# Attention scores head by head on quarters of the matrix array, in place of keys laid out in a block diagonal

## What was changed

Each head is multiplied by itself: its 64 dimensions are 64 rows of the array (partitions 0 to 63 or 64 to 127), and its queries are taken 64 tokens at a time, which are 64 columns. So four products of 64x64 with 72 moving columns cover the four quarters of the array. A chunk has 16 of them (4 pairs, 2 halves of the tokens, 2 heads) in place of 4 (8 for a cut chunk). `halves(n, c)` gives the two halves, each with its batch, so that a cut chunk has no more products than a full one. A bank now holds the four first heads or the four second heads of the pairs, and both banks end with the last pair; `scores(n, c)` makes both groups. The pooled keys are used where DVE writes them: `k_sum` has two slots and stands where `k_diag` stood, and `place_k`, the zeros and the semaphore `k_pooled` go. PE waits for `k_reduced` in its place, and for both shifts of the last chunk. Probabilities are written with a stride, so that they lie by pairs as before. The idle products take the identity as both operands and no longer wait for DVE's zeros.

```diff
+def halves(n, c):
+    return [(h * DH, DH, n - 1 if c * P + h * DH < SHIFT * n else n) for h in range(P // DH)]
...
-        k_diag = at("k_diag", KD_AT, [P, 2, PAIRS, 2 * KEYS])
+        k_sum = at("k_sum", KS_AT, [P, 2, PAIRS, KEYS])
...
-            def scores(n, k):
-                c, g = divmod(k, GROUPS)
...
+            def scores(n, c):
...
-                if n > 0 and k == 0:
+                if n > 0 and c == 0:
                     pe.wait_ge(q_loaded, 16 * (n + 1))
-                    pe.wait_ge(k_pooled, 2 * (min(n, BATCH - 1) + 1))
-                if n > 0 and k >= 2:
-                    pe.wait_ge(shift_done, GROUPS * before(n) + k - 1)
-                for row, rows, b in chunks(n)[c]:
-                    for e in range(2):
-                        p = 2 * g + e
-                        last = nc.tensor.matmul(score_bank(n, k)[row:row + rows, e * 2 * KEYS:(e + 1) * 2 * KEYS],
-                                                q_sb[:, c, p, row:row + rows], k_diag[:, b % 2, p, :],
-                                                start=True, stop=True)
-                last.then_inc(scores_done, 1)
+                    pe.wait_ge(k_reduced, 2 * (min(n, BATCH - 1) + 1))
+                if n > 0 and c >= 1:
+                    pe.wait_ge(shift_done, GROUPS * (before(n) + c))
+                for p in range(PAIRS):
+                    if n == 0 and c == 0 and p % 2 == 0:
+                        pe.wait_ge(k_reduced, p // 2 + 1)
+                    for row, rows, b in halves(n, c):
+                        for g in range(GROUPS):
+                            own_rows = slice(g * DH, (g + 1) * DH)
+                            last = nc.tensor.matmul(
+                                score_bank(n, GROUPS * c + g)[row:row + rows, p * KEYS:(p + 1) * KEYS],
+                                q_sb[own_rows, c, p, row:row + rows], k_sum[own_rows, b % 2, p, :], start=True, stop=True)
+                            if p == PAIRS - 1 and row + rows == P:
+                                last.then_inc(scores_done, 1)
...
             pe.wait_ge(ident_done, 1)
-            pe.wait_ge(zeroed, 1)
             idle_products(att_ps, 6)
-            for k in range(GROUPS * len(chunks(0))):
-                scores(0, k)
+            for c in range(len(chunks(0))):
+                scores(0, c)
...
-            def place_k(b, half):
-                act.wait_ge(k_reduced, 2 * b + half + 1)
-                cs = slice(2 * half, 2 * half + 2)
-                for e in range(2):
-                    rows = slice(e * DH, (e + 1) * DH)
-                    last = nc.scalar.copy(k_diag[rows, b % 2, cs, e * KEYS:(e + 1) * KEYS], k_sum[rows, cs])
-                last.then_inc(k_pooled, 1)
...
-                if b > 0:
-
-                    dve.wait_ge(k_pooled, 2 * (b - 1) + half + 1)
...
-            nc.vector.memset(k_diag[:], 0.0).then_inc(zeroed, 1)
```

More of the change, by code:

```diff
@@ L82 @@
 STAGE_AT = BENT_AT + 2 * T
-KD_AT = STAGE_AT + max(KRAW, VRAW)
-VS_AT = KD_AT + 2 * PAIRS * 2 * KEYS
+KS_AT = STAGE_AT + max(KRAW, VRAW)
+VS_AT = KS_AT + 2 * PAIRS * KEYS
 TAIL_AT = VS_AT + VTILES * DH
@@ L119, in build @@
         ident = sb("ident", [P, P])
-        k_sum = sb("k_sum", [P, PAIRS, KEYS])
         own = sb("own", [P, 2])
@@ L146, in build @@
         stage = at("stage", STAGE_AT, [P, max(KRAW, VRAW)])
-        k_diag = at("k_diag", KD_AT, [P, 2, PAIRS, 2 * KEYS])
+        k_sum = at("k_sum", KS_AT, [P, 2, PAIRS, KEYS])
         v_sum = at("v_sum", VS_AT, [P, VTILES, DH])
         prob_tail = at("prob_tail", TAIL_AT, [P, CHMAX, 2 * PAIRS * TAIL])
-        prob = at("prob", PROB_AT, [P, CHMAX, GROUPS, HG * KEYS])
+        prob = at("prob", PROB_AT, [P, CHMAX, PAIRS, 2 * KEYS])
         out_sb = at("out_sb", OUT_AT, [P, KT, T])
@@ L176, in build @@
         k_reduced = sem("k_reduced")
-        k_pooled = sem("k_pooled")
         v_halved = sem("v_halved")
@@ L224, in v_raw, with of_group @@
             return v_raw_0[:] if b == 0 else stage[:, 0:VRAW]
+        def of_group(c, g):
+            return prob[:, c].rearrange("p a (e k) -> p a e k", e=2)[:, :, g, :]
         def pair_of(i):
@@ L426, in normalise @@
                 pool.wait_ge(rcp_done, i)
-                tails = prob[:, c].rearrange("p g k -> p (g k)").rearrange("p (a r) -> p a r", r=PAIR_ROWS)[:, :, P:]
+                tails = prob[:, c, :, P:]
                 second = row_rcp[:, c, :].rearrange("p (a e) -> p a e", e=2)[:, :, 1]
@@ L435, in normalise @@
                 pool.wait_ge(tail_done, i)
-                pr = prob[:, c].rearrange("p g (h k) -> p (g h) k", k=KEYS)
+                pr = prob[:, c].rearrange("p a (e k) -> p (a e) k", k=KEYS)
                 nc.gpsimd.tensor_tensor(pr, pr, row_rcp[:, c, :].unsqueeze(2).to_broadcast([P, HEADS, KEYS]),
@@ L489, in second_product @@
                         last.then_inc(acc_done, 1)
-            def scores(n, k):
-                c, g = divmod(k, GROUPS)
[L493 to L497, removed]
+            def scores(n, c):
+                if n == 0 and c < 2:
+                    pe.wait_ge(q_part_loaded[c], 16)
+                if n == 0 and c == 2:
                     pe.wait_ge(q_loaded, 16)
-                if n > 0 and k == 0:
+                if n > 0 and c == 0:
                     pe.wait_ge(q_loaded, 16 * (n + 1))
-                    pe.wait_ge(k_pooled, 2 * (min(n, BATCH - 1) + 1))
-                if n > 0 and k >= 2:
-                    pe.wait_ge(shift_done, GROUPS * before(n) + k - 1)
-                for row, rows, b in chunks(n)[c]:
-                    for e in range(2):
-                        p = 2 * g + e
-                        last = nc.tensor.matmul(score_bank(n, k)[row:row + rows, e * 2 * KEYS:(e + 1) * 2 * KEYS],
-                                                q_sb[:, c, p, row:row + rows], k_diag[:, b % 2, p, :],
-                                                start=True, stop=True)
-                last.then_inc(scores_done, 1)
+                    pe.wait_ge(k_reduced, 2 * (min(n, BATCH - 1) + 1))
[12 more added lines that the diff above has]
+                                last.then_inc(scores_done, 1)
             def turn(n, i, bank):
@@ L517, in turn @@
                     else:
-                        k = PAIR_ROWS * pair_of(i)
-                        cols = prob[:, c].rearrange("p g k -> p (g k)")[:, k:k + P]
+                        cols = prob[:, c, pair_of(i), 0:P]
                     last = nc.tensor.transpose(bank[:, c * P:(c + 1) * P], cols, ident[:])
@@ L535, in attention @@
                 if 0 <= s - 2 < len(chunks(n)):
-                    for g in range(GROUPS):
-                        scores(n, GROUPS * (s - 2) + g)
+                    scores(n, s - 2)
                 if s == 9:
@@ L607, in idle_products @@
                 for _ in range(count):
-                    nc.tensor.matmul(bank, ident[:], k_diag[:, 1].rearrange("p a k -> p (a k)")[:, 0:T], start=True, stop=True)
+                    nc.tensor.matmul(bank, ident[:], ident[:].unsqueeze(1).to_broadcast([P, T // P, P]), start=True,
+                                     stop=True)
             def sum_values(tiles, bank):
@@ L691, in copy_sums @@
                     nc.scalar.copy(out_sb[:, m, :], acc_ps[:, m, :]).then_inc(acc_read_act, 1)
-            def place_k(b, half):
-                act.wait_ge(k_reduced, 2 * b + half + 1)
-                cs = slice(2 * half, 2 * half + 2)
-                for e in range(2):
-                    rows = slice(e * DH, (e + 1) * DH)
-                    last = nc.scalar.copy(k_diag[rows, b % 2, cs, e * KEYS:(e + 1) * KEYS], k_sum[rows, cs])
-                last.then_inc(k_pooled, 1)
             def exponent(n, c, g):
                 act.wait_ge(shift_done, GROUPS * (before(n) + c) + g + 1)
-                pr = prob[:, c, g, :]
+                pr = of_group(c, g)
                 nc.scalar.activation(pr, pr, ACT.Exp, scale=SCORE_SCALE).then_inc(exp_done, 1)
@@ L775, in block_body @@
                         nch = len(chunks(att))
-                        if s == 1 and att < BATCH:
-                            place_k(att, 0)
-                            place_k(att, 1)
                         if 0 <= s - 2 < nch:
@@ L792, in block_body @@
                         round_x2(blk + 1 - BLOCKS, s - 8)
-            place_k(0, 0)
-            place_k(0, 1)
             for c in range(3):
@@ L857, in pool_k @@
                 dve.wait_ge(k_loaded[half], 16 * (b + 1))
-                if b > 0:
-                    dve.wait_ge(k_pooled, 2 * (b - 1) + half + 1)
                 kr = k_raw.rearrange("p (c t o) -> p c t o", c=PAIRS, o=POOL)
                 cs = slice(2 * half, 2 * half + 2)
-                nc.vector.tensor_reduce(k_sum[:, cs], kr[:, cs], AX_X, ALU.add).then_inc(k_reduced, 1)
+                nc.vector.tensor_reduce(k_sum[:, b % 2, cs], kr[:, cs], AX_X, ALU.add).then_inc(k_reduced, 1)
             def split_v(b):
@@ L911, in shift @@
```

(7 more changed lines are left out.)

## What the kernel has to compute

```python
# q, k, v: (8 batches, 8 heads, 576 positions, 64)
k_p = k.reshape(B, H, 72, 8, D).mean(axis=3)        # keys pooled 8 to 1
v_p = v.reshape(B, H, 72, 8, D).mean(axis=3)
scores = scale * np.matmul(q, k_p.transpose(0, 1, 3, 2))
attn = np.exp(scores - np.max(scores, axis=-1, keepdims=True))
attn = attn / (np.sum(attn, axis=-1, keepdims=True) + 1e-09)
x = np.matmul(attn, v_p)                            # 4608 tokens x 512
h = x @ w_in1;  x = g1(h) @ w_out1                  # 512 -> 2048 -> 512
h = x @ w_in2;  y = (h - np.tanh(h)) @ w_out2       # 512 -> 2048 -> 512
```

## Where the time went without the edit

| | |
|---|---|
| median of three runs | 1691.45 us |
| the profiled execution, its own time | 1691.3 us |
| its span (first to last instruction) | 1689.6 us |
| PE busy | 1682.0 us (100%), 7720 products |
| PE's weight loads | 1396.7 us (83%) |
| DVE busy | 733.3 us (43%) |
| ACT busy | 517.2 us (31%) |
| POOL busy | 181.1 us (11%) |
| mean DMA | 46 GB/s |

### One profiled run, no edit

The page is one execution under the profiler, slowest core; times in us unless marked ns, Lnnn a source line. Parts: engine busy times, 40 slices in busy tenths (PEclk is TensorE's granted clock), DMA queues, the critical chain, the costliest instruction groups (busy, mean ns, idle before and its releaser), DMA issues.

```text
span 1689.6 us, 18029 instructions
## 1 busy us (share of the span) xinstructions
PE 1682.0 (100%) x7720; PEld 1396.7 (83%) x7720; DVE 733.3 (43%) x1214; ACT 517.2 (31%) x914; POOL 181.1 (11%) x153
## 2 busy tenths in 40 slices
PE   8999999999999999999999999999999999999999
PEld 6888888888888888888888888888888888888887
DVE  6646556565655655554443323232322323232322
ACT  5533333333333333322343222222222222222221
POOL 4721111030201103000143000000000000000000
PEclk9999999999999999999999999999999999999999
DMA  9103020110302011010233010101010101010000
GB/s 342 66 1 116 1 87 29 50 66 3 114 1 88 28 51 38 7 44 1 75 100 125 1 50 1 50 1 50 1 50 1 50 1 50 0 50 1 26 0 25
DMA packets 29023, 77.69 MB, mean 46 GB/s; under 512 B 1424, under 2 KB 1424, under 8 KB 26896
## 3 DMA queue, kind: packets, MB, share of 16 engines
q1 hardware_dynamic: 28944, 76.55, 12.9%
HBM read 57.67 MB, written 18.87 MB: 45 GB/s over the span
## 4 chain that ended last, share of the span: by engine, by line
PE 99%; DVE 0%; ACT 0%; issue 0%
PE acc_ps L486 46%; PE h_ps L478 34%; PE att_ps L478 7%; PE score_ps L478 6%; PE score_ps L529 1%; PE att_ps L508 1%; PE score_ps L508 1%; PE att_ps L520 1%; PE att_ps L529 0%; PE att_ps L608 0%; PE score_ps L530 0%; PE score_ps L613 0%; PE score_ps L520 0%; PE acc_ps L608 0%; PE att_ps L530 0%; PE acc_ps L613 0%
## 5 line engine op out<-in xcount | busy, mean ns | idle before, releaser
L486 PE MATMUL acc_ps<-g_hi,wout_hi 128*128 128x512 f32 x1152 | 449.1, 390 | 0.0
L486 PE MATMUL acc_ps<-g_hi,wout_lo 128*128 128x512 f32 x1152 | 448.3, 389 | 0.0
L486 PE MATMUL acc_ps<-g_lo,wout_hi 128*128 128x512 f32 x1152 | 448.3, 389 | 0.0
L478 PE MATMUL h_ps<-x_hi,win_hi 128*128 128x512 f32 x828 | 328.6, 397 | 0.0
L478 PE MATMUL h_ps<-x_hi,win_lo 128*128 128x512 f32 x828 | 322.9, 390 | 0.0
L478 PE MATMUL h_ps<-x_lo,win_hi 128*128 128x512 f32 x828 | 322.5, 389 | 0.0
L847 DVE TENSOR_TENSOR h_ps<-h_ps,bent 128x512 f32<-128x512 f32 x207 | 144.8, 700 | 295.6 <-ACT bent L671 208.7
L486 PEld LDWEIGHTS acc_ps<-g_hi,wout_lo 128*128 128x128 f32 x1152 | 216.3, 188 | 45.2
L486 PEld LDWEIGHTS acc_ps<-g_hi,wout_hi 128*128 128x128 f32 x1152 | 216.4, 188 | 44.5
L486 PEld LDWEIGHTS acc_ps<-g_lo,wout_hi 128*128 128x128 f32 x1152 | 216.2, 188 | 44.4
L836 DVE TENSOR_TENSOR g_lo<-h_ps,g_hi 128x512 fp32r<-128x512 f32 x207 | 142.9, 690 | 124.5 <-ACT g_hi L675 124.5
(11 more groups left out here) (136 smaller groups left out, 1479.3 us busy)
## 6 DMA issues: line engine op xcount, KB each, us to landing
stage<-kT SPq DMA_DIRECT2D x16, 576.0 KB, 4.7
x2T_scratch<-out_sb SPq DMA_DIRECT2D x9, 1024.0 KB, 4.2
x_lo<-x2T_scratch SPq DMA_DIRECT2D x9, 1024.0 KB, 7.3
win_raw<-w_in SPq DMA_DIRECT2D x8, 1024.0 KB, 9.5
wout_raw<-w_out SPq DMA_DIRECT2D x8, 1024.0 KB, 9.6
q_sb<-qT SPq DMA_DIRECT2D x8, 1024.0 KB, 4.8
yT<-out_sb SPq DMA_DIRECT2D x8, 1024.0 KB, 5.1
stage<-v SPq DMA_DIRECT2D x7, 1024.0 KB, 5.3
```

The costliest lines, as they stand in the source:

```text
L478: last = nc.tensor.matmul(h_bank(j, layer), w[:, c, j * P:(j + 1) * P], x_[:, c, :], start=(c == 0 and i == 0), stop=(c == KT - 1 and i == 2))
L486: last = nc.tensor.matmul(acc_ps[:, m, :], w[:, j, m * P:(m + 1) * P], g[:, j % GRING, :], start=(j == 0 and i == 0), stop=(j == FT - 1 an ...
```

## Expected

PE was taken as the bound, busy 1682.0 of 1689.6 us. Full chunks -0.8, cut chunks -1.7 and the start -0.3 gave -2.8 us, so 1688.6 us against the median; range 1684 to 1706, the forecast's own 1686 to 1695.

## On the chip

The kernel needs nearly the same time, 0.35% less.

The changed kernel takes 1686.15 us (median of 7 runs, 1685.72 to 1687.02), the kernel before 1691.84 (7 runs, 1691.42 to 1692.71): a ratio of 0.9965, 95% interval 0.9955 to 0.9975, so 5.7 us faster. The forecast was 1688.6 with 1684 to 1706 as its range: the sign of the sum and the mechanism hold, the gain is twice the size.

What follows compares the result with a forecast made beforehand.

Steps and rivals of the forecast that it cites:

- Full chunks: Scores of the 28 uncut chunks inside steps: 1.45 us each becomes 1.42, together -0.8 us (-2.8 to +4.2).
- what the stream loses by feeding four quarters in place of two: Allowance in each chunk's scores for feeding four array quarters: 0.07 us taken, above a lower bound of 1.35.
- my base of 1.84: Time of a cut chunk before, taken as model for every changed chunk: 1.84 less 0.49 of halved streaming gives 1.35 us.
- the upper bound: Slowest chunk allowed, 1.60 us: 0.05 lost for each of four pairs of heads and as much at the start, 0.25.
- Cut chunks: Scores of the 4 chunks cut in two parts: 1.84 us each becomes 1.42, together -1.7 us (-2.0 to -1.0).
- Going over and back: Switching PE between whole-array products and parts: 0.39 us a chunk, taking back nearly all of the 0.49 saved by halved streaming.
- The start: Before block 1's steps: earlier idle products and first maximum, passed on by DVE's inverse and POOL, -0.3 us (-0.6 to +0.1).
- Costed at nothing: ACT's 32 copies, strided access by DVE and ACT, and PE's longer wait for both shifts: no effect on the time.
- The two heads take turns: Rival: quarters sharing columns run one after the other, a chunk takes 1.91 us, total 1705 us; chance 0.21.
- The stream can't feed four: Rival: records are fed only every 0.061 us, a chunk takes 2.81 us, total 1734 us; chance 0.12.
- Going over is cheaper: Rival: half of the 0.39 us is the cut chunk's own, a chunk takes 1.22 us, total 1682 us; chance 0.12.
- The signs: Profile marks of a right forecast, among them 1.35 to 1.6 us around all 32 chunks and 0.32 us ahead of each.

Runs made afterwards that it cites:

- quarter: Changed kernel with all four pairs' products of one quarter of the array made before the next quarter's: 1715.76 us, ratio 1.0142.
- by-twos: Changed kernel with two products of a quarter in a row, then the next quarter, and a second such round for the other pairs: 1687.02 us, ratio 0.9970.
- the repeats: Both kernels measured once more without edits: changed kernel 1686.23 us, kernel before 1691.36 us (one run).
- `half`: Changed kernel without the score products of pairs 0 and 1 in blocks 1 to 8: 1676.93 us, ratio 0.9909.
- `rows_only`: Changed kernel with chunks not halved by tokens, so two row halves of the array with all 128 columns: 1695.99 us, ratio 1.0025.

## Afterwards

### Why the forecast was right, and where its size was off

- *Full chunks, 1.42 - 1.45 = -0.03 each, -0.8 us.* Measured 1.320 - 1.447 = -0.127, -3.6 us. This is the term that failed, and the step in it is "what the stream loses by feeding four quarters in place of two", for which I took 0.07 above the 1.35. Measured is 0.03 below the 1.35. Nothing that shows is lost in feeding: the quarters start 7 ns apart and then run at 0.0625 each. And my base of 1.84 holds some 0.05 us that the change doesn't pay. I had looked for them in the wrong place: the 0.54 in place of 0.49 up to the change of bank is the longer distance behind a visit's first record (0.17 to the second in the cut chunk, where 0.12 is usual), and the change pays this too (0.11 where 0.06 is usual). The first half then changes its bank without a pause. The second half starts afresh there, 0.17 us from its fifth to its sixth record (53.12 to 53.29), and its last record starts 0.06 us after the other half's. That is the order's price and not the bank's, as the quarter and by-twos experiments show: four records of a half follow each other there, and two in the change. In the upper bound I had even charged the 0.05 four times. Near break-even such 0.1 us, 28 times, are half the result.
- *Cut chunks, -0.42 each, -1.7 us.* Measured -0.52, -2.1 us: the same error.
- *Going over and back costs about 0.39 us and takes back most of what halving the streaming gives.* Right, and the base of the forecast: two column halves, two row halves and four quarters all pay it (0.36 in the change, once the streaming and the order's share are taken out).
- *The start, -0.3 us.* 0.3 in the two profiles, but by the repeats this is within what the start does by itself. That its gain ends at the values' load wasn't foreseen, and the path was misread: the turning follows PE's own values and idle products, not DVE's inverse by way of POOL. That the size came out at 0.3 is luck.
- *Costed at nothing.* Right: copies back on ACT cost nothing, PE waits for neither DVE nor ACT inside the steps.
- *The two heads take turns, 1705.* Refuted: row halves are at work at once with two halves and with four quarters.
- *The stream can't feed four, 1734.* Refuted: 32 records start within 0.51 us, 0.016 each, and 64 within 1.16. The rule of the Trainium skill (TensorE: Matmul & The Clock Gate, Part 1), some 62 ns for each MATMUL with hardware decode off, doesn't bind here; no run tells whether decode is on or 32 records were fetched ahead, but 64 in a row at 0.018 make the second unlikely to be all. The other figure of the Trainium skill (the same page, Part 3), tiles that start about 4 ns apart, gave a chunk of 1.36 us and a sum of -4.7 us, nearer to what was measured than mine; the trace shows 7 ns, but for two records in each quarter, so it agrees with the figure at about 3.5 each.
- *Going over is cheaper, 1682.* Not so; 0.36 us are left of 0.39.
- *The signs.* The chunks' 1.32 us lies below the 1.35 to 1.6 that I had named, and the total, 1686.15, at the very end of the forecast's own 1686 to 1695. That it is inside at all is partly luck: the products behind the chunks gave 0.4 us back, which no term held.

The chance of 0.28 for faster by over 0.2% was low for the same reason: a bound of 1.35 was taken as the end of the range on the good side, and the truth lay beyond it.

### What to carry to other kernels

Small products on parts of the array run at once by rows as well as by columns, but each visit from whole-array products costs about 0.36 us here, so the streaming saved in one visit must exceed that. Deal the products out in turn, one for each part, and never many to one part in a row (two in a row cost 0.06 us a chunk here): the same 16 products, one quarter after the other, take 0.90 us longer and make a loss of 24 us out of a gain of 6. When a nearby row is the model for a new form, look at which of its losses come from its order before charging them to the new one.

### What was not expected of the hardware

As far as three orders show it, a part of the array holds about six instructions that wait, and a full one holds up all others: the second quarter starts when the first has six left, and the time of another order was worked out from it to 0.01 us (1.39 for 1.38). With 72 moving columns, records that load 128 columns come 0.112 us apart, and those that load 64 come 0.0625 apart. And the eleven distances behind a chunk's second hidden product take 2.51 us in `half`, 2.52 in `rows_only` and `by_twos`, 2.54 for a full chunk before and 2.55 in the change, where a step without scores takes 2.49: between these forms up to 0.04 us a chunk, or 1.3 us in all, hang on the number and order of score records. Why, stays open.
